# An attention and gated feed-forward kernel in split float32: order of the partial products, place of one z piece, and form of one down projection

## The chip, the cores and the metric

The kernel runs on one core of one Trainium2 chip. The metric is the device time of one execution in microseconds. Three runs are given, with their median. One execution was also taken by the hardware profiler; its rows are in microseconds from the start of its span.

## What is computed

For each of 4 batches with a sequence of 3136, a model width of 256 and 64 columns of z:

```python
scores = (1 / S) * (z @ z.T)
attn = maximum(scores, 0) ** 2
x = u * (attn @ v)
h = maximum(x @ w_in, 0)                      # w_in: 256 x 1024
conv = sum(conv_w[k] * shift(h, k) for k in range(3))   # along the sequence, padded by zeros
out = (h * sigmoid(conv)) @ w_out             # w_out: 1024 x 256
```

All arrays are float32. Each operand of a matrix product is split into a rounded part (`_hi`) and the residue of the rounding (`_lo`). A product is then three matmuls that add up in PSUM: hi by hi, and the two of a hi with a lo.

## The kernel before

**Tiling.** The 28 blocks are columns of the sequence: 7 blocks of each batch, 448 columns wide, and in the last batch three of 512, three of 448 and one of 256. Block `n` belongs to batch `n // 7`. A block's attention is 13 steps (`PAIRS`), one for each pair of 128-row tiles of the batch; the last step has a single tile of 64 rows of z. So "(6, 12)" below is block 6, step 12. Matmuls of the steady blocks use half the array: one works on the upper 64 rows and one on the lower 64, and the two run as a pair side by side (the functions with `half` in their names, and `scores` and `attend`). The functions `up` and `down` use the whole array; they serve block 27, and `down` also pairs 1 to 3 of block 26.

**Stages.** In step (n, p) PE runs: the first half of `attend(n, p)`, the up and down projections that are due, `scores` three steps ahead (`AHEAD`), the second half of `attend`, and the second half of a due down projection. ACT takes relu of the scores out of PSUM and rounds. DVE multiplies (line 873), subtracts to get residues (lines 894, 924, 955, 988), multiplies by u at the block's end (line 918), and runs two taps of the convolution (lines 934, 942) and the gate (line 948). The projections of block m run during blocks m+1 and m+2, at steps given by tables written out by hand (`USUAL`, `NARROW` for block 26, `ALONE` for block 27). The 1024 feed-forward columns are four pairs F of two tiles. `ps_s` holds scores, `ps_av` the sum over v, `ps_h` the up and `ps_y` the down projection; each has two banks and a single buffer, so the next user waits until the last one is read. Each engine runs its own instructions in order, and waits on semaphores.

**Pieces.** z, v and the weights come as pieces of 512 columns through a ring of six raw buffers (`RING`). `LATER_AT` says at which step ACT rounds each piece of the next batch, counted from the first step of the batch's last block: 0 to 12 lie in that block, and from 13 on in the next batch's first block. DVE splits the piece one step later, at the end of its step. SP issues the loads in a fixed order; a load waits until the piece six places earlier is split. SP's order around the change of batch is: v pieces 4 and 5, z piece 2, v piece 6, a store, v piece 7, z piece 3, v pieces 8, 9 and 10, then u of the next block, the z window of the block after it, and v pieces 11 and 12. v piece 10 stands six places behind z piece 2.

**Waits that matter here.** `up_half` waits before pair 0 for `x_split` (DVE's residue of x, line 924); ACT's rounding of x (line 687) comes before it and signals `x_rounded`. `down_half` and `down` wait for `gated_split` (DVE, line 955), with `gated_rounded` (ACT, line 735) ahead of it. The second half of a half-array projection waits until the first has ended (`down_turned`), since both add into the same banks. Block 26's pair 0 falls due in step (27, 12), which has a first half only. There both halves of the down projection stand back to back. `HALVED` is 1, the number of block 26's pairs that use halves. Pair 3 of block 27 is handled in two parts (`end_gated_rounded`, `end_gated_split`). After it ACT copies one output bank, DVE the other, and SP stores each.

Of the kernel before, what the change touches and what calls it, by code (L numbers as in the profile page):

```python
# [10 lines left out]
P = 128  # L11
# [3 lines left out]
FF, TAPS = 1024, 3  # L15
# [13 lines left out]
CM = MODEL // P  # L29
# [20 lines left out]
def v_tiles(k):  # L50
# [8 lines left out]
            ("z", 2): 9, ("v", 6): 14, ("v", 7): 15, ("z", 3): 16, ("v", 8): 17, ("v", 9): 18, ("v", 10): 19,  # L59
# [57 lines left out]
HALVED = sum(step < PAIRS for step in NARROW["down"])  # L117
# [3 lines left out]
def program(nc, z_win, z_all, v_all, u_win, w_all, conv_w, out):  # L121
    with ExitStack() as ctx:
# [260 lines left out]
        def _(pe):  # L383
# [110 lines left out]
            def up_half(m, F, second):  # L494

                if second:
                    pe.wait_ge(up_turned, 2 * (m * FP + F) + 2)
                else:
                    if F == 0:
                        pe.wait_ge(*split_done(place(0, "w", WIN - 1)))  # L500
                        pe.wait_ge(x_split, m + 1)
                    if m == BLOCKS - 2 and F == FP - 1:
                        pe.wait_ge(y_ready, m)
                    elif m + F > 0:
                        pe.wait_ge(h_ready, m * FT + 2 * F)
                turn = int(second)
                k = 0
                for c in range(CM):
                    for w, x in ((w_hi, x_hi), (w_hi, x_lo), (w_lo, x_hi)):
# [8 lines left out]
            def down_half(m, F, second):  # L518
# [3 lines left out]
                else:  # L522
# [5 lines left out]
                    if m == BLOCKS - 2 and F == 0:  # L528
                        pe.wait_ge(h_ready, m * FT + FT)
# [33 lines left out]
            def down(m, F):  # L563

                parts = m == BLOCKS - 1 and F == FP - 1
                if not parts:
                    pe.wait_ge(gated_split, m * FP + F + 1)
                if m == BLOCKS - 2 and F == HALVED:
                    pe.wait_ge(down_done, 2 * (m * FP + F))
                if m == BLOCKS - 1 and F == 0:  # L570
                    pe.wait_ge(h_ready, m * FT + 4)
                g_hi, g_lo = gated_parts(m, F)
                for e in range(2):
                    if parts:
                        pe.wait_ge(end_gated_split, e + 1)
                    for c in range(CM):
                        at = CM * FF + (2 * F + e) * MODEL + c * P
                        for k, (w, g) in enumerate(((w_hi, g_hi), (w_hi, g_lo), (w_lo, g_hi))):
# [3 lines left out]
                        if e == 1:  # L582
                            done.then_inc(down_done, 1)

            def middle(n, p):
# [5 lines left out]
                for m, F in due(n, p, "down"):  # L591
                    down_half(m, F, False)

            def end(n, p):

                for m, F in due(n, p, "down"):
                    down_half(m, F, True)
# [605 lines left out]
```

## Time and profile before

| what | value |
| --- | --- |
| runs | 1593.31, 1594.45, 1594.44 us |
| median | 1594.44 us |
| profiled execution | 1593.01 us |
| span of the profiled execution | 1591.2 us |
| granted TensorE clock | 1.000 over the span |
| busy: PE, DVE, ACT | 1583.9, 1390.1, 1168.6 us |
| share of the chain of work that ended last: PE, DVE, ACT | 96%, 1%, 1% |

A timeline row gives the start, the time that the merged instructions took, engine, source line, operation, output and inputs, shapes and how many were merged; in brackets stands the idle time before it and what ended that. `64*128` is a half-array matmul, `128*128` a whole one. Matmuls are pipelined, so a row's time is longer than the distance to the next start, and starts are what to compare. The chain of waits is followed back from the last instruction. The DMA view gives the size and the median time from issue to landing.

### The profile page before, as it was taken

How to read it: one execution, taken by the hardware profiler on the slowest of the kernel's cores; microseconds unless marked ns; L12 is line 12 of the kernel's file. 1: busy time of each engine (PE TensorE's matmuls, PEld its weight loads, DVE VectorE, ACT ScalarE, POOL GpSimd, SP SyncE). 2: the span in 40 equal slices, each digit the busy share in tenths (PEclk: the TensorE clock that was granted, in tenths of full speed). 3: DMA queues.
4: the chain of work that ended last, by engine and by line, in shares of the span. 5: the costliest groups of instructions: out<-in, count | busy, mean ns of one | idle time of the engine just before them, and what ended most of it. 6: DMA issues, size and time to landing. Idle time of an engine off the chain costs nothing.

```text
span 1591.2 us, 37716 instructions
## 1 busy us (share of the span) xinstructions
PE 1583.9 (100%) x15592; PEld 1564.9 (98%) x15592; DVE 1390.1 (87%) x1940; ACT 1168.6 (73%) x2008; POOL 37.4 (2%) x36
## 2 busy tenths in 40 slices
PE   9999999999999999999999999999999999999999
PEld 7999999999999999999999999999999999999998
DVE  7898888899988888889998888888999888888888
ACT  7777777687777777778786777677877667777777
POOL 6200000000000000000000000000000000000000
PEclk9999999999999999999999999999999999999999
DMA  5100000111000000011210000001210000000000
GB/s 161 39 19 18 25 19 30 53 46 58 23 21 28 30 13 19 30 53 45 65 33 14 19 30 13 19 31 54 64 51 21 14 32 14 19 32 14 16 20 31
DMA packets 29770, 53.16 MB, mean 33 GB/s; under 512 B 2720, under 2 KB 19744, under 8 KB 29600
## 3 DMA queue, kind: packets, MB, share of 16 engines
q1 hardware_dynamic: 29600, 50.76, 9.9%
q8 instruction: 124, 2.03, 0.5%
q14 instruction: 46, 0.38, 0.1%
HBM read 37.89 MB, written 12.85 MB: 32 GB/s over the span
## 4 chain that ended last, share of the span: by engine, by line
PE 96%; DVE 1%; ACT 1%; POOL 0%; issue 0%; DMA 0%; SPq 0%; ACTq 0%
PE ps_av L488 50%; PE ps_h L512 16%; PE ps_y L538 16%; PE ps_s L404 12%; POOL v_lo L1135 0%; ACT attn_hi L670 0%; DMA raw<-v_all 0%; DVE attn_lo L894 0%; ACT attn L661 0%; PE ps_s L579 0%; PE ps_s L444 0%; PE ps_s L441 0%; DVE v_lo L955 0%; DVE attn L873 0%; PE ps_s L436 0%
## 5 line engine op out<-in xcount | busy, mean ns | idle before, releaser
L661 ACT ACTIVATE attn<-ps_s 128x448 f32<-128x448 f32 (+2 forms) x650 | 318.5, 543 | 377.5 <-PE ps_s L404 376.0
L873 DVE SCALAR_TENSOR_TENSOR attn<-ps_s,attn 128x448 f32<-128x448 f32 (+2 forms) x650 | 374.9, 619 | 124.0 <-ACT attn L661 122.5
L488 PE MATMUL ps_av<-attn_hi,v_hi 64*128 64x448 f32 (+2 forms) x2740 | 450.6, 359 | 1.2 <-DVE x_sb L918 0.8
L488 PE MATMUL ps_av<-attn_hi,v_lo 64*128 64x448 f32 (+2 forms) x2740 | 450.9, 359 | 0.4 <-POOL v_lo L1135 0.2
L488 PE MATMUL ps_av<-attn_lo,v_hi 64*128 64x448 f32 (+2 forms) x2740 | 450.2, 359 | 0.5 <-DVE attn_lo L894 0.5
L894 DVE TENSOR_TENSOR attn_lo<-attn,attn_hi 128x896 fp32r<-128x896 f32 (+3 forms) x363 | 384.6, 1059 | 57.3 <-ACT attn_hi L670 32.1
L670 ACT ACTIVATE attn_hi<-attn 128x896 fp32r<-128x896 f32 (+3 forms) x363 | 335.9, 925 | 0.1
L488 PEld LDWEIGHTS ps_av<-attn_hi,v_hi 64*128 64x128 f32 x2740 | 325.6, 184 | 5.5 <-issue 2.7
L488 PEld LDWEIGHTS ps_av<-attn_hi,v_lo 64*128 64x128 f32 x2740 | 325.8, 184 | 3.8 <-POOL v_lo L1135 1.7
L488 PEld LDWEIGHTS ps_av<-attn_lo,v_hi 64*128 64x128 f32 x2740 | 326.2, 184 | 3.3 <-DVE attn_lo L894 1.1
L404 PE MATMUL ps_s<-z_mv,z_hi 64*128 64x448 f32 (+2 forms) x1296 | 274.7, 360 | 0.0
L512 PE MATMUL ps_h<-x_hi,w_hi 64*128 64x448 f32 (+1 forms) x856 | 196.0, 363 | 0.4 <-issue 0.2
L512 PE MATMUL ps_h<-x_lo,w_hi 64*128 64x448 f32 (+1 forms) x856 | 195.8, 362 | 0.0
L512 PE MATMUL ps_h<-x_hi,w_lo 64*128 64x448 f32 (+1 forms) x856 | 195.5, 362 | 0.0
L538 PE MATMUL ps_y<-g_lo,w_hi 64*128 64x448 f32 (+2 forms) x832 | 191.4, 363 | 0.0
L538 PE MATMUL ps_y<-g_hi,w_hi 64*128 64x448 f32 (+2 forms) x832 | 191.2, 363 | 0.0
L538 PE MATMUL ps_y<-g_hi,w_lo 64*128 64x448 f32 (+2 forms) x832 | 191.0, 363 | 0.0
L404 PEld LDWEIGHTS ps_s<-z_mv,z_hi 64*128 64x128 f32 x1296 | 179.4, 184 | 1.5 <-DVE attn L873 0.8
L404 PE MATMUL ps_s<-z_mv,z_lo 64*128 64x448 f32 (+2 forms) x648 | 146.6, 359 | 0.0
L934 DVE SCALAR_TENSOR_TENSOR g_sb<-h_sb,taps,g_sb 128x448 f32<-128x448 f32 (+3 forms) x218 | 141.3, 690 | 0.0
L942 DVE SCALAR_TENSOR_TENSOR g_sb<-h_sb,taps,g_sb 128x448 f32<-128x448 f32 (+3 forms) x218 | 140.3, 685 | 0.0
L721 ACT ACTIVATE g_sb<-h_sb,taps 128x448 f32<-128x448 f32 (+3 forms) x218 | 134.3, 669 | 0.0
(141 smaller groups left out, 1901.9 us busy)
## 6 DMA issues: line engine op xcount, KB each, us to landing
raw<-v_all SPq DMA_DIRECT2D x48, 256.0 KB, 2.7
u_sb<-u_win SPq DMA_DIRECT2D x24, 448.0 KB, 3.8
out<-y_sb SPq DMA_DIRECT2D x21, 448.0 KB, 2.9
z_raw<-z_win SPq DMA_DIRECT2D x24, 224.0 KB, 3.7
raw<-z_all SPq DMA_DIRECT2D x12, 256.0 KB, 3.6
raw<-w_all SPq DMA_DIRECT2D x8, 256.0 KB, 2.9
u_sb<-u_win SPq DMA_DIRECT2D x3, 512.0 KB, 3.5
out<-y_sb SPq DMA_DIRECT2D x3, 512.0 KB, 2.6
```

The costliest lines, as they stand in the source:

```text
L404: done = mm(scores_bank(n, p)[:, e, 0:WIDTHS[n]], w[rows, at:at + P], z_mv[rows, n % 2, z, 0:WIDTHS[n]], start=k == 0, stop=k == 2)
L488: done = mm(ps_av[:, c, 0:WIDTHS[n]], v[rows, j * MODEL + c * P:j * MODEL + (c + 1) * P], a[rows, 2 * slot(n, p) + e, 0:WIDTHS[n]], start= ...
L512: done = mm(pair_bank(m, F)[:, e, 0:WIDTHS[m]], w[rows, at:at + P], x[rows, c, 0:WIDTHS[m]], start=k == 0 and not second, stop=k == 3 * CM ...
L538: done = mm(ps_y[:, c, 0:outputs(m)], w[rows, at:at + P], g[rows, e, 0:outputs(m)], start=F == 0 and e == 0 and k == 0 and not second, sto ...
L661: act.activation(attn[:, slot(n, p), e, 0:WIDTHS[n]], scores_bank(n, p)[:, e, 0:WIDTHS[n]], ACT.Relu, scale=1.0 / SEQ / SEQ).then_inc(relu ...
L670: act.activation(attn_hi[:, at:at + k, 0:WIDTHS[n]], attn[:, slot(n, p), 0:k, 0:WIDTHS[n]], ACT.Copy).then_inc(attn_rounded, 1)
L721: act.activation(gated(m, f // 2)[:, f % 2, 0:outputs(m)], h_sb[:, f, 0:outputs(m)], ACT.Copy, scale=taps[:, 0, f:f + 1]).then_inc(tap0_re ...
L873: dve.scalar_tensor_tensor(a, scores_bank(n, p)[:, e, 0:WIDTHS[n]], 0.0, a, ALU.max, ALU.mult).then_inc(attn_ready, 1)
L894: dve.tensor_tensor(attn_lo[:, at:at + k, cols], attn[:, slot(n, p), 0:k, cols], attn_hi[:, at:at + k, cols].bitcast(F32), ALU.subtract).t ...
L934: dve.scalar_tensor_tensor(g, h_sb[:, f, HALO:HALO + outputs(m)], taps[:, 1, f:f + 1], g, ALU.mult, ALU.add).then_inc(tap1_ready, 1)
L942: dve.scalar_tensor_tensor(g, h_sb[:, f, 2 * HALO:2 * HALO + outputs(m)], taps[:, 2, f:f + 1], g, ALU.mult, ALU.add).then_inc(conv_ready, 1)
```

## The change

It has three parts.

1. `up_half` runs its three products in another order: w_hi by x_hi, w_lo by x_hi, w_hi by x_lo, each over both halves of the model width. Before pair 0 it waits for the rounded x, and for the residue only ahead of the third product. `down` does the same with the gated operand, and goes over both tiles within a product.
2. z piece 2 of each later batch is rounded 4 steps later: at 13, the first step of the batch's first block, in place of 9. Its split by DVE follows in the second step.
3. The down projection of block 26's pair 0 uses the whole array and stands at the end of step (27, 12). The wait of pair 1 for it is gone.

```diff
-            ("z", 2): 9, ("v", 6): 14, ("v", 7): 15, ("z", 3): 16, ("v", 8): 17, ("v", 9): 18, ("v", 10): 19,
+            ("z", 2): 13, ("v", 6): 14, ("v", 7): 15, ("z", 3): 16, ("v", 8): 17, ("v", 9): 18, ("v", 10): 19,
...
-HALVED = sum(step < PAIRS for step in NARROW["down"])
...
-                        pe.wait_ge(x_split, m + 1)
+                        pe.wait_ge(x_rounded, m + 1)
...
-                for c in range(CM):
-                    for w, x in ((w_hi, x_hi), (w_hi, x_lo), (w_lo, x_hi)):
+                for w, x in ((w_hi, x_hi), (w_lo, x_hi), (w_hi, x_lo)):
+                    if k == 2 * CM and F == 0 and not second:
+                        pe.wait_ge(x_split, m + 1)
+                    for c in range(CM):
...
             def down(m, F):
 
-                parts = m == BLOCKS - 1 and F == FP - 1
-                if not parts:
-                    pe.wait_ge(gated_split, m * FP + F + 1)
-                if m == BLOCKS - 2 and F == HALVED:
-                    pe.wait_ge(down_done, 2 * (m * FP + F))
+                if m == BLOCKS - 2 and F == 0:
+                    pe.wait_ge(y_ready, m)
+                    pe.wait_ge(h_ready, m * FT + FT)
                 if m == BLOCKS - 1 and F == 0:
                     pe.wait_ge(h_ready, m * FT + 4)
+                parts = m == BLOCKS - 1 and F == FP - 1
                 g_hi, g_lo = gated_parts(m, F)
-                for e in range(2):
-                    if parts:
-                        pe.wait_ge(end_gated_split, e + 1)
-                    for c in range(CM):
-                        at = CM * FF + (2 * F + e) * MODEL + c * P
-                        for k, (w, g) in enumerate(((w_hi, g_hi), (w_hi, g_lo), (w_lo, g_hi))):
+                for k, (w, g) in enumerate(((w_hi, g_hi), (w_lo, g_hi), (w_hi, g_lo))):
+                    for e in range(2):
+                        if parts and k != 1:
+                            pe.wait_ge(end_gated_split if k else end_gated_rounded, e + 1)
+                        if not parts and k != 1 and e == 0:
+                            pe.wait_ge(gated_split if k else gated_rounded, m * FP + F + 1)
+                        for c in range(CM):
+                            at = CM * FF + (2 * F + e) * MODEL + c * P
                             done = mm(down_bank(m)[:, c, 0:outputs(m)], w[:, at:at + P], g[:, e, 0:outputs(m)],
...
-                        if e == 1:
-                            done.then_inc(down_done, 1)
+                            if e == 1 and k == 2:
+                                done.then_inc(down_done, 1)
...
             def end(n, p):
 
                 for m, F in due(n, p, "down"):
-                    down_half(m, F, True)
+                    if m < BLOCKS - 2:
+                        down_half(m, F, True)
+                    else:
+                        down(m, F)
```

On DVE around the change from block 6 to block 7, the first of the three changes of batch. `x_sb<-ps_av,u_sb` is the product with u of block 6, the last two rows stand in step (7, 1) and (7, 2). Before:

```order
L948 TENSOR_TENSOR g_sb<-h_sb,g_sb 128x2x448 [waits gate_ready]
L988 TENSOR_TENSOR z_lo<-raw,z_hi 128x512 [waits piece_rounded]
L873 SCALAR_TENSOR_TENSOR attn<-ps_s,attn 128x448 [waits relu_ready] x2
L894 TENSOR_TENSOR attn_lo<-attn,attn_hi 128x2x448 [waits attn_rounded]
L918 TENSOR_TENSOR x_sb<-ps_av,u_sb 128x448 [waits attn_used,u_loaded]
L918 TENSOR_TENSOR x_sb<-ps_av,u_sb 128x448
...
L934 SCALAR_TENSOR_TENSOR g_sb<-h_sb,taps,g_sb 128x448 [waits tap0_ready] x2
L873 SCALAR_TENSOR_TENSOR attn<-ps_s,attn 128x448 [waits relu_ready] x2
```

The same place after the change:

```order
L952 TENSOR_TENSOR g_sb<-h_sb,g_sb 128x2x448 [waits gate_ready]
L877 SCALAR_TENSOR_TENSOR attn<-ps_s,attn 128x448 [waits relu_ready] x2
L898 TENSOR_TENSOR attn_lo<-attn,attn_hi 128x2x448 [waits attn_rounded]
L922 TENSOR_TENSOR x_sb<-ps_av,u_sb 128x448 [waits attn_used,u_loaded]
L922 TENSOR_TENSOR x_sb<-ps_av,u_sb 128x448
...
L938 SCALAR_TENSOR_TENSOR g_sb<-h_sb,taps,g_sb 128x448 [waits tap0_ready] x2
L992 TENSOR_TENSOR z_lo<-raw,z_hi 128x512 [waits piece_rounded]
L877 SCALAR_TENSOR_TENSOR attn<-ps_s,attn 128x448 [waits relu_ready] x2
```

The split of the z piece (line 988, now 992) moved from ahead of the product with u to behind the convolution of step (7, 1).

On PE at the end of the attention of block 27, the down projection of block 26's pair 0 and the start of pair 1. Its gated operand lies in the room of v by then (`v_hi`, `v_lo`). Before:

```order
L538 MATMUL ps_y<-v_hi,w_hi 128x448 [waits y_ready,h_ready,down_done,gated_split]
L538 MATMUL ps_y<-v_hi,w_hi 128x448
L538 MATMUL ps_y<-v_lo,w_hi 128x448 x2
L538 MATMUL ps_y<-v_hi,w_lo 128x448 x2
...
L538 MATMUL ps_y<-v_hi,w_hi 128x448 [waits down_turned]
L538 MATMUL ps_y<-v_hi,w_hi 128x448
...
L579 MATMUL ps_y<-v_hi,w_hi 128x448 [waits down_done,gated_split]
L579 MATMUL ps_y<-v_lo,w_hi 128x448
L579 MATMUL ps_y<-v_hi,w_lo 128x448
```

The same place after the change:

```order
L579 MATMUL ps_y<-v_hi,w_hi 128x448 [waits gated_rounded,h_ready,y_ready]
L579 MATMUL ps_y<-v_hi,w_hi 128x448 x3
L579 MATMUL ps_y<-v_hi,w_lo 128x448 x4
L579 MATMUL ps_y<-v_lo,w_hi 128x448 [waits gated_split]
L579 MATMUL ps_y<-v_lo,w_hi 128x448 x3
L579 MATMUL ps_y<-v_hi,w_hi 128x448 [waits gated_rounded]
L579 MATMUL ps_y<-v_hi,w_hi 128x448 x3
```

Twenty-four half-array matmuls with a wait in their middle and one behind them became 12 whole ones, and the four that use the residue stand last.

## Rows read from the trace of the kernel before

**Rows 1.** Page, busy time, share of the span and instructions of each engine.
```profile
PE 1583.9 (100%) x15592; PEld 1564.9 (98%) x15592; DVE 1390.1 (87%) x1940; ACT 1168.6 (73%) x2008; POOL 37.4 (2%) x36
```

**Rows 2.** Timeline of PE in a steady stretch of block 7, an up projection's halves.
```profile
390.52 0.40 PE L512 MATMUL ps_h<-x_hi,w_hi 64*128 64x448 f32 x2
390.72 0.40 PE L512 MATMUL ps_h<-x_lo,w_hi 64*128 64x448 f32 x2
```

**Rows 3.** Timeline of PE at the change from block 6 to block 7.
```profile
379.88 0.47 PE L404 MATMUL ps_s<-z_mv,z_hi 64*128 64x448 f32 x2
380.19 0.37 PE L404 MATMUL ps_s<-z_mv,z_lo 64*128 64x448 f32 x2
...
381.59 0.37 PE L538 MATMUL ps_y<-g_hi,w_lo 64*128 64x448 f32 x2
382.04 0.67 PE L488 MATMUL ps_av<-attn_hi,v_hi 64*128 64x448 f32 x4
382.52 0.60 PE L488 MATMUL ps_av<-attn_hi,v_lo 64*128 64x448 f32 x4
```

**Rows 4.** Timeline of DVE over the same stretch.
```profile
378.07 0.68 DVE L988 TENSOR_TENSOR z_lo<-raw,z_hi 128x512 fp32r<-128x512 f32 x1
...
380.74 1.15 DVE L918 TENSOR_TENSOR x_sb<-ps_av,u_sb 128x448 f32<-128x448 f32 x2
```

**Rows 5.** Timelines of DVE, PE, SP and ACT in block 7's first steps.
```profile
393.41 1.15 DVE L873 SCALAR_TENSOR_TENSOR attn<-ps_s,attn 128x448 f32<-128x448 f32 x2
...
395.92 0.40 PE L404 MATMUL ps_s<-z_mv,z_hi 64*128 64x448 f32 x2
...
368.43 10.68 SPq L333 DMA_DIRECT2D raw<-v_all  x3
...
402.15 0.98 ACT L661 ACTIVATE attn<-ps_s 128x448 f32<-128x448 f32 x2 [0.96 <-PE ps_s L404]
```

**Rows 6.** DMA view from 380 to 400 us: issues, KB each, median us to landing.
```profile
z_raw<-z_win SPq DMA_DIRECT2D x1, 224.0 KB, 4.6
```

**Rows 7.** Timelines of DVE and PE around block 0's first up projection, in block 1.
```profile
52.62 1.08 DVE L924 TENSOR_TENSOR x_lo<-x_sb,x_hi 128x896 fp32r<-128x896 f32 x1
53.62 1.15 DVE L873 SCALAR_TENSOR_TENSOR attn<-ps_y,attn 128x448 f32<-128x448 f32 x2
...
53.13 0.57 PE L488 MATMUL ps_av<-attn_lo,v_hi 64*128 64x448 f32 x4
53.85 0.47 PE L512 MATMUL ps_h<-x_hi,w_hi 64*128 64x448 f32 x2 [0.15 <-DVE x_lo L924]
```

**Rows 8.** Timelines of DVE and PE around block 26's first up projection, in block 27.
```profile
1531.55 1.08 DVE L924 TENSOR_TENSOR x_lo<-x_sb,x_hi 128x896 fp32r<-128x896 f32 x1
...
1532.06 0.43 PE L488 MATMUL ps_av<-attn_lo,v_hi 64*128 64x256 f32 x4
1532.74 0.47 PE L512 MATMUL ps_h<-x_hi,w_hi 64*128 64x448 f32 x2 [0.24 <-issue]
```

**Rows 9.** Timeline of PE, block 26's down projections of pairs 0 and 1.
```profile
1565.83 0.47 PE L538 MATMUL ps_y<-v_hi,w_hi 64*128 64x448 f32 x2
...
1567.36 0.47 PE L538 MATMUL ps_y<-v_hi,w_hi 64*128 64x448 f32 x2
...
1569.02 0.44 PE L579 MATMUL ps_y<-v_hi,w_hi 128*128 128x448 f32 x1 [0.17 <-PE ps_y L538]
...
1571.50 0.28 PE L558 MATMUL ps_h<-x_hi,w_hi 128*128 128x256 f32 x1
```

**Rows 10.** Timeline of DVE, the first tap of block 27.
```profile
1573.92 0.89 DVE L934 SCALAR_TENSOR_TENSOR attn<-h_sb,taps,attn 128x258 f32<-128x258 f32 x2 [0.42 <-ACT attn L721]
```

**Rows 11.** End of the kernel: timeline of ACT, chain of waits (PE), timeline of SP.
```profile
1585.40 0.76 ACT L834 ACTIVATE v_hi<-g_sb 128x258 fp32r<-128x258 f32 x2 [0.48 <-DVE g_sb L1081]
...
1585.08 3.15 PE ps_s L579 x24
...
1588.30 0.82 SPq L378 DMA_DIRECT2D out<-u_sb  x2
```

More of the change, by code:

```diff
@@ L527, in down_half @@
                         pe.wait_ge(y_ready, m)
-                    if m == BLOCKS - 2 and F == 0:
-                        pe.wait_ge(h_ready, m * FT + FT)
                     if m == 0:
@@ L591, in middle @@
                 for m, F in due(n, p, "down"):
-                    down_half(m, F, False)
+                    if m < BLOCKS - 2:
+                        down_half(m, F, False)
             def end(n, p):
                 for m, F in due(n, p, "down"):
-                    down_half(m, F, True)
+                    if m < BLOCKS - 2:
+                        down_half(m, F, True)
+                    else:
+                        down(m, F)
             pe.wait_ge(blank_ready, 1)
```

## The prediction

> **What bounds the kernel now.** I read the page first. TensorE (PE) is busy for 1583.9 of 1591.2 us [rows 1], so the sum is made on PE and the other engines count only where PE waits for them. The list of waits names hardly 4 us of PE idle. But matmul ends are modelled and overlap, so a short wait shows as a wider step between two starts and not as idle time. I therefore read starts. In steady running one pair of half-array matmuls (64 rows each, 448 columns) starts every 0.20 us [rows 2], through whole blocks. From block 1 to block 24 the only places where the step widens are the three changes of batch. The reader is to see in the rows where a start comes later than "previous start + 0.20 us per pair", and which engine ended something just before it. The granted clock is full over the whole span, so no time is in the clock.
>
> **The change, part by part.** No matmul, transfer or elementwise operation is added or taken away. Only order and waits change, so all the gain has to come out of late starts.
>
> *The z piece.* At the end of block 6 DVE splits the third z piece in 0.68 us right after step 10, and then runs on without a gap until the product with u (line 918, 1.15 us) starts at 380.74 and ends at 381.89 [rows 4]. PE waits for two things in that queue: the score matmuls start their second product 0.31 us after the first, where 0.20 is the pace (0.11 late), and the next block's attention starts 0.45 us after the last down projection (0.25 late), with its first four halves taking 0.48 instead of 0.40 (0.08) [rows 3]. Together 0.44 us. Consecutive rows of DVE overlap by 0.07 to 0.08 (52.62 + 1.08 = 53.70 against a next start at 53.62 [rows 7]), so the split holds the queue for 0.61 us. Without it the product with u ends at 381.28, and PE gets there at 381.79 less the 0.11 of the first wait, 381.68. So both waits go, with 0.4 us of cover. The same two late starts stand at the changes into blocks 14 and 21, the last one with 512 columns a little larger. 3 x 0.44 = 1.32, taken as 1.4 us for the wider third one; the bounds are 1.0 (only the wait for u goes) and 1.5.
>
> Where the piece goes, ACT rounds it in the first step of the new block and DVE splits it in the second, behind the convolution. That convolution ends at about 393.4, where the next product on the scores starts [rows 5]. It now starts 0.61 us later and ends at 395.2 instead of 394.56; PE asks for it at 395.92 [rows 5]. So the split is hidden there by 0.7 us of DVE lead, and costs up to its whole 0.68 us if that lead is gone. On ACT the rounding falls into one of its waits for scores, at this place over 1 us. The move also reaches SP. The load of v piece 10 reuses the z piece's buffer and waits for its split: before, three v loads took from 368.43 to 379.11, which is the end of the old split [rows 5]. Now SP stands at this load until about 394.1, and behind it are the load of u for block 7 (not needed before the block's end) and that of the z window for block 8. The window lands 4.6 us after its issue [rows 6]: 394.1 plus about 1.0 for two issues ahead plus 4.6 gives 399.7, and a share for v piece 10 running beside it makes 400 to 400.7. ACT converts the window as the last but one thing before 402.15, a start ahead of which it idled 0.96 us [rows 5]. So it may stand up to 0.3 us and takes that out of its idle time: cost 0, bound 0.3 us at each of three places.
>
> *Up projections.* The first half of pair 0 waited for the residue of x and now waits for it only after 8 of its 12 matmuls (4 pairs, 0.8 us). In the steady blocks PE did not wait here: nothing. In block 1 PE was ready at 53.13 + 0.40 = 53.53, the residue's subtraction ended at 53.70, and PE started at 53.85 [rows 7]: 0.32 late, and 0.08 more in a slow start. But the next score matmuls, 1.2 us further on, overwrite scores that DVE reads until 53.62 + 1.15 = 54.77 [rows 7]; PE would now ask at about 54.7. So part of the 0.4 turns into this next wait: I take 0.25, bounds 0.1 and 0.4. In block 27 PE was ready at 1532.06 + 0.23 = 1532.29 and started at 1532.74, with the subtraction ending at 1532.63 [rows 8]: 0.45. The next score product's operand is finished by 1533.3, PE asks at 1533.6, so it stays: 0.45, bounds 0.2 and 0.5 (DVE is nearly full there and could hold PE back later).
>
> *Block 26's first down projection whole.* As two halves of 12 matmuls it took from 1565.83 to 1569.02, 3.19 us for 12 x 0.20 = 2.40 us of work, because the second half waits until the first has drained (start at 1567.36), and pair 1 waits until the second has drained [rows 9]. The 12 whole-array matmuls of pair 1 take 2.48 us, slow first one included [rows 9]; so the whole form costs 2.40 to 2.48, and PE runs 0.7 to 0.8 us ahead from there. A rule of the Trainium skill speaks against this: "TensorE: Matmul & The Clock Gate", section on packing small matmuls, says that a weight load overlaps matmuls in flight only when the row group differs, which whole-array matmuls never offer. By its 107 ns for a load of 128 columns, 12 open loads would cost an estimated 1.3 us and the edit would lose 0.5. The row disagrees: 12 whole matmuls with 12 loads took the time of 12 pairs.
>
> Not all of the 0.75 is kept. The end of the kernel runs on DVE. It stood idle 0.42 us before 1573.92, waiting for ACT and through it for block 27's first up projection, and after that has no gap of over 0.2 us up to the end [rows 10]. So DVE takes 0.42 of PE's lead, and then is late itself.
>
> *The last down projections.* The last rounding of the gated operand ends at 1585.40 + 0.76 = 1586.16 and moves with DVE to 1585.74. Before, PE had 24 matmuls from 1585.08 on, 3.15 us, ending at 1588.23 [rows 11], because pair 2 needed its residue first. Now pair 2 starts on its rounded operand without a wait and is through by about 1585.5; then 2 matmuls of pair 3 can run, and after 1585.74 ten are left: 10 x 0.12 + 0.16 for the drain + 0.15 for the restart = 1587.25. That is 0.98 us earlier, the 0.42 included. Something is given back: both output halves now get their last product in the last two matmuls, 0.12 us apart instead of 0.36, and the two stores are issued one behind the other (0.82 us for both [rows 11]). 0.98 - 0.24 = 0.74 us, bounds 0.3 (DVE's lead is lost on the way) and 1.0.
>
> *Sum.* 1.4 + 0.25 + 0.45 + 0.74 = 2.84 us; lower bounds 1.0 + 0.1 + 0.2 + 0.3 = 1.6, less up to 0.9 for the window; upper 1.5 + 0.4 + 0.5 + 1.0 = 3.4. The profiled execution took 1593.01 us (span 1591.2 and 1.8 around it), 1.43 under the median of 1594.44. Profiled, I expect 1590.2 and a span of 1588.4; against the median 1594.44 - 2.84 = 1591.6.
>
> **The rivals.**
> (a) The gains in the last blocks are swallowed by DVE. For it: it is busy without a break after 1573.9. Against: it was PE that released it there. It would leave 1.4 + 0.25 + 0.2 = 1.85 us: 1592.6.
> (b) More is freed than the rows show: the x residue's wait and the score waits hide further slow restarts of 0.08 us. Upper bound 3.4 us and something over it: 1590.9.
> (c) The z piece's new place costs what the old one did. The window for the block after next comes late and stops ACT, which works in order, so the relu for the scores behind it is late. It decides from about 1.3 us of lateness beyond my 400 (0.96 idle and the conversion's share), and PE feels it after 1.4 us more of DVE lead. At 2 us beyond that, three times, 6.0 us are lost: 1594.44 - 2.84 + 6 = 1597.6. Some of it without reaching so far is likelier: 1593.
> (d) Slower by pace. The new order of the up projections loads other weights for each pair, where before two pairs in a row had the same w_hi columns, and walks over both halves of x within one product. All 2568 up matmuls are touched. If each took 2.4 ns more (the pace 0.205 instead of 0.20 per pair), 6.2 us would be lost, and from 1.1 ns on the gain is eaten: 1594.44 - 2.84 + 6.2 = 1597.8. Against it: attention uses new weights for every pair and runs at the same 0.40 us per four halves once started [rows 3], and the number of weight loads already equals that of matmuls.
> (e) Whole-array loads stand open, as the rule above says. Place: block 26's first down projection only; 0.5 lost instead of 0.42 to 0.75 won: about 1592.6.
> (f) The wait after 8 matmuls doesn't do what it says: if PE's queue holds all 12 back until the residue is there, 0.7 us of gain fall away: 1592.3.
>
> **How the numbers follow.** Forecast 0.68; (a) 0.09; (b) 0.06; (c) 0.06; (d) 0.04; (e) 0.02; (f) 0.05. About 0.2% (3.2 us, so 1591.25 and 1597.6) is what a measurement of this kernel can tell from no change. The forecast lies just inside that bound. With 0.4 us of doubt in the sum and as much in a median of runs that spread over 1.1 us, I give it 0.30 of its 0.68 beyond the bound; with (b) that is 0.35 for faster. Slower is (d) and the far end of (c): 0.06. The rest, 0.59, is the same. The range starts 0.9 us under (b), for the spread of the median, at 1590.0 and goes to 1593.8, over (a), (e), (f) and the near part of (c). It leaves out the far part of (c) and (d), and the tails of the spread.
>
> **What would show it.** Right: at each change of batch the starts run on at 0.20 us per pair through the product with u, and the attention of blocks 7, 14 and 21 starts without a late step; DVE's split stands in the second step of the block and the next scores are on time. ACT idles less than before ahead of the fifth step's relu and PE not at all. Block 1's first up projection starts at about 53.5 and its next scores are up to 0.15 late. Block 27's starts 0.45 earlier relative to the attention before it. From the first to the last matmul of block 26's pair 0 it takes 2.4 us with pair 1 directly behind, and DVE's 0.42 us of idle time before its first tap of block 27 is gone. The last matmul starts about 1 us earlier than the rest of the shift explains. Wrong: a pace in the up projections other than 0.20 per pair, a wait of ACT for the window, late score starts three to six steps into blocks 7, 14 and 21, or an unchanged distance from DVE's first tap of block 27 to the end of the span.

## The result and the profile after

| | before | after |
| --- | --- | --- |
| median of 13 runs each, same chip | 1593.48 us (1592.89 to 1594.56) | 1591.11 us (1589.80 to 1592.19) |
| ratio, 95% interval | | 0.9984 [0.9976, 0.9991] |
| profiled execution | 1593.01 us, span 1591.2 | 1592.19 us, span 1590.4 |
| granted TensorE clock | 1.000 | 1.000 |

The changed kernel is 0.16% faster, 2.4 us of the medians. 1591.6 was forecast, as 2.84 us under a median of before of 1594.44. Over 13 runs before has 1593.48, from which the same gain would have given 1590.6. The profiled execution of after shows only 0.8 us of the gain, because it began late: the experiments below explain this.

The page of after, busy time of each engine (of before: [rows 1]). The kernel is bound by PE as it was:

```profile
PE 1581.6 (99%) x15580; PEld 1571.3 (99%) x15580; DVE 1392.6 (88%) x1940; ACT 1168.0 (73%) x2008; POOL 37.5 (2%) x36
```

**Change of batch.** Timeline of PE and DVE in after at the change from block 6 to block 7, to be held against [rows 3] and [rows 4]:

```profile
381.13 0.42 PE L403 MATMUL ps_s<-z_mv,z_hi 64*128 64x448 f32 x2
381.33 0.42 PE L403 MATMUL ps_s<-z_mv,z_lo 64*128 64x448 f32 x2
...
382.73 0.42 PE L537 MATMUL ps_y<-g_hi,w_lo 64*128 64x448 f32 x2
382.93 0.62 PE L487 MATMUL ps_av<-attn_hi,v_hi 64*128 64x448 f32 x4
383.33 0.62 PE L487 MATMUL ps_av<-attn_hi,v_lo 64*128 64x448 f32 x4
...
381.41 1.14 DVE L922 TENSOR_TENSOR x_sb<-ps_av,u_sb 128x448 f32<-128x448 f32 x2
```

Both late starts are gone. The second score product follows after 0.20 us (0.31 before), the attention after 0.20 (0.45), and its first four halves take 0.40 (0.48).

Timelines of DVE, ACT and SP in block 7's first steps, where the z piece went, and the DMA view from 380 to 404 us ([rows 5], [rows 6]):

```profile
394.24 0.68 DVE L992 TENSOR_TENSOR z_lo<-raw,z_hi 128x512 fp32r<-128x512 f32 x1
394.84 1.15 DVE L877 SCALAR_TENSOR_TENSOR attn<-ps_s,attn 128x448 f32<-128x448 f32 x2
...
401.26 0.57 ACT L635 ACTIVATE z_mv<-z_raw 128x448 fp32r<-128x448 f32 x1
...
402.99 0.98 ACT L665 ACTIVATE attn<-ps_s 128x448 f32<-128x448 f32 x2 [0.96 <-PE ps_s L403]
...
369.72 25.56 SPq L332 DMA_DIRECT2D raw<-v_all  x3
395.32 1.06 SPq L344 DMA_DIRECT2D u_sb<-u_win  x1
396.43 0.61 SPq L348 DMA_DIRECT2D z_raw<-z_win  x1
...
z_raw<-z_win SPq DMA_DIRECT2D x1, 224.0 KB, 4.1
```

SP stands 25.56 us at three v loads, until the split has ended; it stood 10.68. The window is issued at 396.43 and lands 4.1 us later, at about 400.5. At this point the execution of after runs 0.84 us behind that of before (402.99 against 402.15 for the same relu of ACT), so on the times of before that is 399.7. ACT takes it at 401.26 without a wait and still idles 0.96 us ahead of its relu, as before.

**First up projections.** Timelines of PE and DVE around block 0's ([rows 7]), then block 26's ([rows 8]):

```profile
54.05 1.09 DVE L928 TENSOR_TENSOR x_lo<-x_sb,x_hi 128x896 fp32r<-128x896 f32 x1
55.06 1.15 DVE L877 SCALAR_TENSOR_TENSOR attn<-ps_y,attn 128x448 f32<-128x448 f32 x2
54.57 0.56 PE L487 MATMUL ps_av<-attn_lo,v_hi 64*128 64x448 f32 x4
54.97 0.56 PE L513 MATMUL ps_h<-x_hi,w_hi 64*128 64x448 f32 x4
...
55.77 0.56 PE L513 MATMUL ps_h<-x_lo,w_hi 64*128 64x448 f32 x4
56.35 0.47 PE L403 MATMUL ps_s<-z_mv,z_hi 64*128 64x448 f32 x2
```

```profile
1531.37 1.09 DVE L928 TENSOR_TENSOR x_lo<-x_sb,x_hi 128x896 fp32r<-128x896 f32 x1
1531.88 0.43 PE L487 MATMUL ps_av<-attn_lo,v_hi 64*128 64x256 f32 x4
1532.11 0.61 PE L513 MATMUL ps_h<-x_hi,w_hi 64*128 64x448 f32 x4
...
1533.31 0.34 PE L403 MATMUL ps_s<-z_mv,z_hi 64*128 64x256 f32 x2
```

Both start directly behind the attention (0.40 and 0.23 us after its last four halves' start; 0.72 and 0.68 before). In block 1 the scores then start 0.58 us after the last product where 0.40 is the pace: 0.18 is taken back by the wait for DVE's read of `ps_y`.

**Block 26's pair 0 and the end.** Timelines of PE and DVE ([rows 9], [rows 10]), then the chain of waits and the last rows of ACT, DVE and SP ([rows 11]):

```profile
1565.53 1.07 PE L579 MATMUL ps_y<-v_hi,w_hi 128*128 128x448 f32 x4
...
1567.24 0.96 PE L579 MATMUL ps_y<-v_lo,w_hi 128*128 128x448 f32 x4
1568.04 0.96 PE L579 MATMUL ps_y<-v_hi,w_hi 128*128 128x448 f32 x4
...
1570.44 0.28 PE L557 MATMUL ps_h<-x_hi,w_hi 128*128 128x256 f32 x1
...
1573.03 0.88 DVE L938 SCALAR_TENSOR_TENSOR attn<-h_sb,taps,attn 128x258 f32<-128x258 f32 x2
```

```profile
1581.01 5.79 PE ps_s L579 x48
...
1586.70 0.39 ACT L867 ACTIVATE u_sb<-ps_s 128x258 f32<-128x258 f32 x1 [1.45 <-PE ps_s L579]
1586.82 0.43 DVE L1123 COPY u_sb<-ps_s 128x258 f32<-128x258 f32 x1 [1.11 <-PE ps_s L579]
1587.12 0.83 SPq L377 DMA_DIRECT2D out<-u_sb  x2
```

Pair 0 takes 2.51 us to pair 1's start (3.19 before), block 27's up projection comes 4.91 us after pair 0's start (5.67), and DVE's 0.42 us of idle time is gone. The last 48 matmuls run in one piece.

**Where the time went.** The table gives distances between starts of PE in the profile of each kernel, in us. "Scores" are the last score product of a block's 13 steps, "first down" is the start of block 26's pair 0. "GpSimd waits" is an added wait that the last experiment explains: it makes all executions begin alike, so this pair shows the change alone.

| stage | before | after | before, GpSimd waits | after, GpSimd waits |
| --- | --- | --- | --- | --- |
| start to the attention ahead of block 0's up | 51.01 | 52.45 | 51.19 | 51.20 |
| to block 1's scores | 35.62 | 35.48 | 35.61 | 35.45 |
| block 1's to 26's scores | 1429.42 | 1427.94 | 1429.57 | 1427.90 |
| to block 26's first down | 49.77 | 49.66 | 49.67 | 49.66 |
| to the last matmul | 22.10 | 20.98 | 22.13 | 20.99 |
| to the second store | 0.77 | 1.00 | 0.77 | 1.00 |
| to the end | 2.52 | 2.89 | 2.51 | 2.42 |
| span | 1591.2 | 1590.4 | 1591.4 | 1588.6 |

### The profile page after: what moved, and what is told of

Read it like the earlier page. It is cut to its first block, busy times and chain, and to the rows that moved or that the text cites. A ratio compares the mean times of both kernels' runs of the same rounds, so it can differ in the third digit from the quotient of the medians.

```text
span 1590.4 us, 37690 instructions
## 1 busy us (share of the span) xinstructions
PE 1581.6 (99%) x15580; PEld 1571.3 (99%) x15580; DVE 1392.6 (88%) x1940; ACT 1168.0 (73%) x2008; POOL 37.5 (2%) x36
## 4 chain that ended last, share of the span: by engine, by line
PE 98%; DVE 1%; ACT 1%; POOL 0%; issue 0%; DMA 0%; SPq 0%; ACTq 0%
PE ps_av L487 51%; PE ps_h L513 16%; PE ps_y L537 16%; PE ps_s L403 12%; PE ps_y L579 1%; PE ps_s L579 0%; POOL v_lo L1139 0%; ACT attn_hi L674 0%; DMA raw<-z_all 0%; DVE attn_lo L898 0%; PE ps_s L443 0%; DVE attn L877 0%; PE ps_s L440 0%; PE ps_h L557 0%; ACT attn L665 0%
## 5 line engine op out<-in xcount | busy, mean ns | idle before, releaser
L487 PEld LDWEIGHTS ps_av<-attn_hi,v_hi 64*128 64x128 f32 x2740 | 330.8, 184 | 2.8 <-issue 1.4
L487 PEld LDWEIGHTS ps_av<-attn_hi,v_lo 64*128 64x128 f32 x2740 | 330.7, 184 | 2.5 <-POOL v_lo L1139 1.8
L487 PEld LDWEIGHTS ps_av<-attn_lo,v_hi 64*128 64x128 f32 x2740 | 330.6, 184 | 2.0 <-DVE attn_lo L898 1.2
L403 PEld LDWEIGHTS ps_s<-z_mv,z_hi 64*128 64x128 f32 x1296 | 183.7, 184 | 0.8 <-issue 0.4
L513 PE MATMUL ps_h<-x_hi,w_hi 64*128 64x448 f32 (+1 forms) x856 | 142.7, 362 | 0.0
L513 PE MATMUL ps_h<-x_hi,w_lo 64*128 64x448 f32 (+1 forms) x856 | 142.7, 362 | 0.0
L513 PE MATMUL ps_h<-x_lo,w_hi 64*128 64x448 f32 (+1 forms) x856 | 142.5, 362 | 0.0
```

The lines of the kernel that those rows point to most:

```text
L403: done = mm(scores_bank(n, p)[:, e, 0:WIDTHS[n]], w[rows, at:at + P], z_mv[rows, n % 2, z, 0:WIDTHS[n]], start=k == 0, stop=k == 2)
L487: done = mm(ps_av[:, c, 0:WIDTHS[n]], v[rows, j * MODEL + c * P:j * MODEL + (c + 1) * P], a[rows, 2 * slot(n, p) + e, 0:WIDTHS[n]], start= ...
L513: done = mm(pair_bank(m, F)[:, e, 0:WIDTHS[m]], w[rows, at:at + P], x[rows, c, 0:WIDTHS[m]], start=k == 0 and not second, stop=k == 3 * CM ...
```

## Experiments: each part alone

**The z piece alone** (before, with this line):

```diff
-            ("z", 2): 9,
+            ("z", 2): 13,
```

> Only the z piece is moved from 9 to 13; everything else as before. My theory (the split stood in DVE's queue ahead of the product with u, and nothing new waits for it at its new place): PE's late starts at the changes into blocks 7, 14 and 21 go, 0.44 to 0.56 us each, and no new ones appear in the six steps behind; 1.4 us in all between the last score of block 2 and that of block 26, ratio 0.9991. Rival (the new place costs what the old one did, through the late z window): ACT waits for the window, and PE starts late by 0.3 us or more three to six steps into those blocks; ratio 1.000. Block 1, and block 27 from its first step on, stay as before in both.

1592.19 us against 1593.49 of before, ratio 0.999 [0.9981, 0.9999]. From block 1's to block 26's scores it took 1427.88 us, 1.54 less than before. The three blocks after the changes of batch account for it: 56.63 to 56.16, 56.67 to 56.16 and 61.14 to 60.55 us, 1.57 together. All other stages together took 0.4 us less, 0.2 of it between block 26's scores and the first down. That is scatter: the kernel with the new order of `down` alone runs the same as before up to there and has 49.59 against 49.77.

**The up projections alone** (the new order, and both waits):

```diff
-                        pe.wait_ge(x_split, m + 1)
+                        pe.wait_ge(x_rounded, m + 1)
...
-                for c in range(CM):
-                    for w, x in ((w_hi, x_hi), (w_hi, x_lo), (w_lo, x_hi)):
+                for w, x in ((w_hi, x_hi), (w_lo, x_hi), (w_hi, x_lo)):
+                    if k == 2 * CM and F == 0 and not second:
+                        pe.wait_ge(x_split, m + 1)
+                    for c in range(CM):
```

> Only the order and the waits of the up projections are changed. My theory: the late start of block 0's first up projection (0.40 us) and block 26's (0.45 to 0.53) go; of the first, 0.1 to 0.3 us comes back at the next scores, which wait for DVE. Steady blocks unchanged at 0.200 us per pair. About 0.65 us in all, ratio 0.9996. Rival (the new order has another pace): the pace of an up projection's pairs differs from 0.200 by 0.002 us or more, 2.6 us per nanosecond and matmul over the 2568 matmuls. The changes of batch keep their late starts.

1592.71 us, ratio 0.9995 [0.9986, 1.0004]. To block 1's scores 35.46 us, 0.16 less. At block 26's up the late start of 0.45 us was gone, but the distance from block 26's scores to the first down was 49.53: 0.24 less than before and 0.03 less than with the z piece alone. So most of the 0.45 was given back inside block 27, which the section on the reasons takes up. From block 1's to block 6's scores, 280.45 us against 280.49: the order costs nothing in the steady blocks.

**The new order with the old wait** (as above, but still waiting for the residue ahead of everything):

```diff
-                for c in range(CM):
-                    for w, x in ((w_hi, x_hi), (w_hi, x_lo), (w_lo, x_hi)):
+                for w, x in ((w_hi, x_hi), (w_lo, x_hi), (w_hi, x_lo)):
+                    for c in range(CM):
```

> The kernel before with the new order of products in the up projections, but the wait for the residue of x left at their start. My theory (the gain there is in the wait alone): block 0's and block 26's first up projections start as late as before (0.32 and 0.45 us behind the attention), 280.5 us from the last scores of block 1 to those of block 6, no gain. Rival (the order has a pace of its own): those 280.5 us, with 20 up projections, change by 0.1 us or more, and part of the gain at block 0 or 26 is there without the earlier start.

1594.13 us in its one execution. The late starts are back: the timeline of PE and DVE at block 26's up.

```profile
1533.39 0.42 PE L488 MATMUL ps_av<-attn_lo,v_hi 64*128 64x256 f32 x4
1534.02 0.68 PE L512 MATMUL ps_h<-x_hi,w_hi 64*128 64x448 f32 x4 [0.21 <-issue]
```

0.63 us between the two starts, and 35.62 us to block 1's scores, as before. Blocks 1 to 6 took 280.47. So the whole gain of this part comes from the later wait, and the order itself has no price.

**Block 26's pair 0 whole, alone** (with the old order of products in `down`):

```diff
                 for m, F in due(n, p, "down"):
-                    down_half(m, F, True)
+                    if m < BLOCKS - 2:
+                        down_half(m, F, True)
+                    else:
+                        down(m, F)
```

> Only block 26's first down projection is done whole, with the old order of products and the old waits for the residue in the whole-array down projections. My theory: the time from its first matmul to that of pair 1 falls from 3.19 to 2.4 to 2.5 us, so PE runs 0.75 us ahead, but the end of the kernel gets only DVE's idle time of 0.42 us before its first tap of block 27: 0.3 to 0.45 us at the end, since the last projections wait for the residue as before. Rival 1 (the end is PE's): all 0.75 us reach the end. Rival 2 (whole-array weight loads stand open): the projection takes 3.7 us, and nothing is won.

1593.13 us, ratio 0.9997 [0.9989, 1.0006]. From the first down to the last matmul 21.52 us, 0.58 less than before. But in this execution the first down came 0.34 us later than before, 50.11 us behind block 26's scores, since the attention ahead of it waited for DVE. Along DVE, from the start of its last residue of attn to its first tap of block 27, the part saved 0.5 us (8.29 against 8.79), a little more than its idle time of 0.42. DVE's idle time before block 27's first tap is gone here too, and the chain of waits now runs along DVE up to the last matmuls:

```profile
1584.40 0.62 DVE v_lo L960
1585.07 3.17 PE ps_s L580 x24
```

**The new order of `down` alone** (pair 0 in halves):

```diff
-                        for k, (w, g) in enumerate(((w_hi, g_hi), (w_hi, g_lo), (w_lo, g_hi))):
+                for k, (w, g) in enumerate(((w_hi, g_hi), (w_lo, g_hi), (w_hi, g_lo))):
```

> Only the order of products in the whole-array down projections is changed (rounded operand's first), block 26's pair 0 stays in halves. My theory: block 27's pairs 2 and 3 start on the rounded operand. PE's step of 0.26 us ahead of pair 2 goes and the last matmul starts 0.4 to 0.6 us earlier relative to DVE's last chain, of which the two stores give back 0.2: 0.2 to 0.4 us at the end. DVE's 0.42 us of idle time before its first tap of block 27 stays. Rival (the residue is the bound at the end all the same): the last matmul keeps its distance of 1.3 us to the last split of the residue, and the end doesn't move.

1593.05 us, ratio 0.9997 [0.9988, 1.0006]. From the first down to the last matmul 21.72 us, 0.38 less. The late start of pair 0's second half stays, DVE waits as before, but PE is through without a break at the end. Timeline of DVE, and the chain's last piece of PE:

```profile
1573.69 0.89 DVE L934 SCALAR_TENSOR_TENSOR attn<-h_sb,taps,attn 128x258 f32<-128x258 f32 x2 [0.36 <-ACT attn L721]
...
1581.88 5.80 PE ps_s L579 x48
```

These two runs tell apart what the two halves of the last stage do. With the whole form alone DVE is the bound at the end, with the order alone it is PE. Together they give 1.12 us, somewhat more than 0.58 + 0.38 = 0.96, which fits the order removing the bound at which the whole form stops. Neither of these two kernels can be told from before by its time, nor can that with the up projections alone; what each part does is read from the stages.

## Experiments: how much room the z piece has

**One step earlier and one later** (after, with `("z", 2): 12` and with `("z", 2): 14`):

> The changed kernel with the z piece one step earlier (12): ACT rounds it in the last step of the batch's last block, behind the rounding of x, and DVE splits it in the first step of the new block. My theory (what counts is that the split is behind the product with u): the late starts into blocks 7, 14 and 21 stay away as with 13, the z window lands earlier, the time is the same as that of the changed kernel within 0.3 us. Rival (the changes of batch profit from an emptier first step): up to 0.3 us per change come back at the first up projection or at the scores of the second step.

> The changed kernel with the z piece one step later still (14, beside v piece 6), so its split by DVE and with it the load of v piece 10, of u and of the z window come about 4 us later. If SP's queue is what limits how late the piece may go: the window lands at about 404.5 where ACT asks for it at about 401.3, ACT waits about 3 us for it, and PE starts late by 0.3 to 1.5 us at the scores or the attention of step 4 or 5 of blocks 7, 14 and 21: 1 to 4 us in all, ratio about 1.001 against the kernel changed. If only DVE's load counts: no late start, the same time as the changed kernel.

At 12: 1590.42 us, ratio 0.9979 [0.9970, 0.9989]. At 14: 1590.39 us, ratio 0.9981 [0.9972, 0.9990] (before beside them: 1593.80). Neither can be told from 13. At 14 the window for the block after next does come late. Timeline of ACT, then of PE, in the kernel with 14:

```profile
402.31 0.58 ACT L635 ACTIVATE z_mv<-z_raw 128x448 fp32r<-128x448 f32 x1 [2.57 <-DMA z_raw<-z_win]
...
404.33 0.60 PE L513 MATMUL ps_h<-x_lo,w_hi 64*128 64x448 f32 x4
404.85 0.47 PE L403 MATMUL ps_s<-z_mv,z_hi 64*128 64x448 f32 x2
```

ACT stood 2.57 us, more than the 0.96 it idles there otherwise, and PE felt 0.12 us of it at 404.85 plus 0.08 in a slow start. Block 7 took 56.41 us against 56.18 in after. At the next two changes of batch ACT waited 1.58 and 1.28 us for the window, which landed 3.7 and 3.9 us after its issue instead of 4.7, and PE felt nothing of it (56.12 and 60.57). So the cost that the move was feared to have begins one step beyond the place chosen, and there it is 0.2 us in all, where 1 to 4 us were expected.

## Experiment: the last products by output half

After, with the last product of block 27's last pair done for one output half and then the other:

```diff
+                    last = parts and k == 2
-                    for e in range(2):
+                    for a in range(2):
...
-                        for c in range(CM):
+                        for i in range(CM):
+                            e, c = (i, a) if last else (a, i)
```

> The changed kernel with its last four matmuls in another order: both tiles for output half 0, then both for half 1, so half 0 is done two matmuls (0.24 us) before the end. By my step the two stores are issued one behind the other and gave back 0.23 us: the distance from the last matmul's start to the second store's issue falls from 1.00 to about 0.77 us, and 0.2 us are won, if the second tile's residue, which all four now wait for, is there in time (it was split 0.4 us before they start). Rival: the four wait for it and the last matmul starts later by what is won.

1590.80 us, ratio 0.9982 [0.9972, 0.9991]. From the last matmul to the second store 0.88 us, against 1.00 in after and 0.77 before. The first bank is free 0.12 us earlier, but SP issues both stores in one go of 0.82 us anyway. A fall to 0.77 was expected; 0.88 is half of it, and 0.1 us is below what the runs can tell.

## Experiment: why executions differ by 1.2 us

The changed kernel's runs fall into two groups with a gap between them (six from 1589.80 to 1590.65 us, seven from 1591.11 to 1592.19), and so do those of before. Of the profiled executions two began block 1 late, after (52.45 us) and the one with the old wait (52.22); all others, changed or not, at 50.8 to 51.2. The first loss is in the opening. Timelines of DVE and GpSimd (POOL) there, first before, then after:

```profile
7.85 1.63 DVE L904 TENSOR_TENSOR attn_lo<-attn,attn_hi 128x448 fp32r<-128x448 f32 x2
7.99 1.01 POOL L1142 CAST v_hi<-raw 128x512 fp32r<-128x512 f32 x1
9.08 1.56 POOL L1135 TENSOR_TENSOR v_lo<-raw,v_hi 128x512 fp32r<-128x512 f32 x1
```

```profile
8.15 2.56 DVE L908 TENSOR_TENSOR attn_lo<-attn,attn_hi 128x448 fp32r<-128x448 f32 x2
7.99 0.62 POOL L1146 CAST v_hi<-raw 128x512 fp32r<-128x512 f32 x1
8.69 1.54 POOL L1139 TENSOR_TENSOR v_lo<-raw,v_hi 128x512 fp32r<-128x512 f32 x1
```

Before, DVE's first half starts ahead of GpSimd's cast, and the cast takes 1.01 instead of 0.62 us. After, the first window landed 0.43 us later, DVE came at 8.15, behind the cast, and then its second half, from 9.01 on, stood behind GpSimd's subtraction, which ended at 10.23; DVE's half ended at 10.71, after 1.70 us (before, it took from 8.45 to 9.48, 1.03 us). In the other late execution the cast was ahead by 0.01 us (7.75 against 7.76). The Trainium skill, "SBUF — State Buffer", section "Who interferes with whom", has it that a VectorE instruction with two inputs in SBUF contends with a GpSimd instruction that reads SBUF, and that the one issued first keeps the other out altogether. The rows of DVE's two halves agree: whichever engine comes second ends about 0.48 us after the first.

The experiment makes GpSimd wait with its subtraction until DVE's second half is done. It was put into after, into after with the last products by output half, and into before; after itself was taken again beside them.

```diff
+                if g == 3:
+                    pool.wait_ge(attn_split, 1)
```

> The changed kernel once more, beside the same runs of before as the three kernels below. Theory: the times of both kernels fall into two groups about 1.1 us apart (before near 1593.1 and 1594.2, after near 1590.2 and 1591.4), which differ in the opening alone: block 1's start at about 51.0 us or at about 52.3 us. Within a group the change is worth 2.8 to 3.0 us. So this kernel's runs again lie near 1590.2 and 1591.4. Rival: the spread comes from all over the program, and the runs lie evenly between 1589.8 and 1592.2.

> After, with one wait more: GpSimd starts its second residue of v only when DVE has split the first pair's second half. Theory: the late opening comes from DVE's second split half (1.03 us in the profile of before, 1.70 in that of after) running beside GpSimd's subtraction, which in the late executions starts first (8.69 us, against 8.45 for DVE's half in before). With the wait the half takes 0.6 to 0.7 us each time, block 1 starts at 50.9 or earlier each time, and the runs form one group near 1590.0 or under, within 0.6 us, a median 0.5 to 1.0 under that of the kernel without the wait. Rival (what starts it is the first window's late landing, 0.4 us): the two groups stay. A second rival: v's second residue comes 0.4 us later and PE waits for it in the second step, and all runs are 0.4 us longer.

> The same with the last product of the last down projection done one output half after the other. Theory: last matmul to second store issue 0.88 instead of 1.00 us, nothing else moves: 0.1 us under the kernel with the wait alone, so near 1589.8. Rival: the time goes by the last packet of the last store, and it is the same.

> Before, with the same wait on GpSimd. Theory: one group near 1592.9, and the distance to the changed kernel with the wait is 2.8 to 3.0 us, the change's own worth without the opening's lottery. Rival: the groups stay, and the distance of the medians is anything from 2.4 to 3.3.

| kernel | median | lowest to highest |
| --- | --- | --- |
| before, 33 runs | 1593.15 | 1592.55 to 1594.25 (25 up to 1593.44, 8 from 1593.74) |
| after, 11 runs | 1590.59 | 1589.62 to 1591.68 (six up to 1590.59, five from 1591.35) |
| after, GpSimd waits | 1590.38 | 1589.70 to 1590.65 |
| the same, by output half | 1590.31 | 1589.81 to 1590.72 |
| before, GpSimd waits | 1593.27 | 1592.88 to 1593.64 |

The late group is gone in all three kernels with the wait. The best executions are not faster for it, against the expectation (block 1 at 50.9 or earlier, a median near 1590.0): GpSimd's subtraction now runs beside DVE's split of a z piece, which takes 1.01 instead of 0.71 us, and block 1 begins at 51.2 instead of 51.0. The timeline of after with the wait:

```profile
7.75 1.60 DVE L908 TENSOR_TENSOR attn_lo<-attn,attn_hi 128x448 fp32r<-128x448 f32 x2
7.85 1.01 POOL L1148 CAST v_hi<-raw 128x512 fp32r<-128x512 f32 x1
...
9.49 1.30 POOL L1141 TENSOR_TENSOR v_lo<-raw,v_hi 128x512 fp32r<-128x512 f32 x1 [0.63 <-DVE attn_lo L908]
10.34 1.01 DVE L992 TENSOR_TENSOR z_lo<-raw,z_hi 128x512 fp32r<-128x512 f32 x1
```

Between the two kernels with the wait stand 2.89 us of the medians and 2.8 us of the spans. That is the change without the spread of the opening. The kernel with the wait and the output halves has the lowest median of these five, though not by more than the runs scatter.

## Why the prediction held

**The z piece: right, a little small.** Forecast 1.4 us with bounds 1.0 and 1.5; the runs show 1.48 (after), 1.54 (z piece alone), 1.58 (after again) and 1.67 (the pair with the wait). Each mechanism was as told: both waits gone at each change, the split hidden in the second step, ACT idle as before (the prediction had it idle less). The window landed at 399.7 on the times of before, where 400 to 400.7 was forecast: the 399.7 of its own sum, without the share for v piece 10. The third change, with wider columns, gave 0.47 to 0.59, and the first two 0.41 to 0.56 against the 0.44 of the sum. 0.1 to 0.16 came back in block 15. The largest figure, 1.67, is not the change's alone: 0.21 of it lies in blocks 22 to 26, which took 340.98 us in before with the wait, 340.79 in before, 340.77 in after with the wait and 340.81 in after.

**Block 0's up: right, smaller.** 0.16 instead of 0.25, inside 0.1 to 0.4. The rival wait that the prediction named (DVE's read of the scores) took 0.18 and brought the slow start of 0.08 back with it.

**Block 26's up: the step failed at "so it stays: 0.45".** The late start went, 0.45 us as forecast (0.68 to 0.23 between starts), and was given back by the end of block 27. The table shows starts of score products in that block, in us from the last ones of block 26, and of the first down behind them:

| kernel | 1st behind the up | 3rd | 4th | 6th | 9th, last | first down |
| --- | --- | --- | --- | --- | --- | --- |
| before, GpSimd waits | 17.95 | 23.82 | 27.92 | 33.73 | 43.65 | 49.67 |
| after, GpSimd waits | 17.49 | 23.43 | 27.59 | 33.53 | 43.63 | 49.66 |
| difference | 0.46 | 0.39 | 0.33 | 0.20 | 0.02 | 0.01 |

The same holds for all fourteen profiled executions: the first down comes 49.53 to 49.69 us behind block 26's scores in the eight without the late start, and 49.57 to 50.11 in the six with it.

No wider step shows where it is lost. The pairs of 256 columns run slower. Timeline of PE, 12 attention pairs (24 matmuls) in before and as many in after with the wait, the first row and the one behind them:

```profile
1537.26 0.42 PE L488 MATMUL ps_av<-attn_hi,v_hi 64*128 64x256 f32 x4
...
1538.62 0.39 PE L538 MATMUL ps_y<-g_hi,w_hi 64*128 64x448 f32 x2
```

```profile
1535.37 0.40 PE L487 MATMUL ps_av<-attn_hi,v_hi 64*128 64x256 f32 x4
...
1536.78 0.37 PE L537 MATMUL ps_y<-g_hi,w_hi 64*128 64x448 f32 x2
```

Six rows of four halves, 12 pairs, take 1.36 us in one and 1.41 in the other: 113 and 118 ns a pair. Between the first and the last score product of the table, take each distance from a matmul's start to the start of the second one behind it, all of 256 columns, which is the pace of a pair. In after with the wait 220 of them are 117 to 119 ns and none 112 to 114; in before with the wait 36 and 184; in after 148 and 52; with the z piece alone none and 220. A matmul is half a pair, so 184 more at the slow pace are 184 x 2.3 ns = 0.42 us, about what was lost (0.44). What chooses the pace stays open. The eight executions without the late start have 148 to 220 at the slow pace. Of the six with it five have 0 to 54, but block 26's pair 0 whole alone has 129, so the missing restart is not the whole answer, and no run tests it by itself.

**The end: the size was right, the step to it was not.** 0.98 us was forecast to the last matmul, 1.07 to 1.14 came (1.12 in after, 1.07 in after again, 1.14 in the pair with the wait), and the stores gave back 0.23 against 0.24. But "DVE takes 0.42 and then is late itself" describes the whole form alone, whose chain ends on DVE. With the new order too, DVE's last residue ends before the third product asks for it, and PE runs its last 48 matmuls in 5.79 us without the drain (0.16) and the restart (0.15) that the sum held. The error was to carry the bound of one part into the sum of both. The prediction also says that no matmul is taken away: the whole form has 12 instructions fewer (15580 against 15592), each over twice the rows, for the same work.

**The rivals.** (a), gains in the last blocks swallowed by DVE, is out as told: the end kept its gain, and block 26's up lost its own to PE's pace, with no wait for DVE; the sum is 2.8, not 1.85. (b), hidden restarts, is a part of the z piece's surplus at most. (c), the late window, is real at 14, where it costs 0.2 us, and absent at 13. (d), pace by order, is out: 280.46 against 280.49 us over blocks 1 to 6, and 280.47 with the order alone. (e) is out as well: 12 whole-array matmuls with 12 weight loads took 2.51 us, the time of 12 pairs and one slow start, not the estimated 1.3 us more that the rule in the Trainium skill, "TensorE: Matmul & The Clock Gate", "Part 3: Packing small matmuls", would give. (f) is out by the row at 1532.11, which starts while the residue is still being made.

**Sum.** In the pair with the wait, by stages: 0.16 + 1.67 + 0.01 + 1.14 - 0.23 + 0.09 - 0.01 = 2.83 us, where 2.84 was forecast. The agreement is better than its parts and in part luck: block 26's up was 0.44 too high, block 0's 0.09, the z piece 0.27 and the end 0.17 too low, the rest is the final store. Of the z piece's 0.27, 0.21 is the scatter in blocks 22 to 26. The range was needed more for the opening: 2.4 us in the first comparison, 2.6 in the second and 2.9 without the late group are the same change. That 1591.11 lies so near the forecast of 1591.6 is luck as well: the median of three runs that it started from was 0.96 us over that of 13, and the gain of the medians was 0.5 us under the forecast one.

## What to carry to other kernels

Where an order of partial products lets the operand that is ready first run first, the gain here was that of the wait and nothing else: look for the places where the engine really starts late, and cost only those. A late start that goes is not yet a gain at the end: follow it start by start through the stages behind it before it is added. Here 0.45 us was gone 26 us later without any wait. When the runs of a kernel fall into two groups, compare within a group, or remove what makes them, before a change of 0.2% is judged.

## What the runs showed of the hardware

- The order of two engines in the opening makes a difference of 1.2 to 1.4 us at block 1. In the two late executions GpSimd's cast started 0.16 and 0.01 us ahead of DVE's first half, in before 0.14 us behind it. A DVE subtraction of 448 columns took 0.65 to 0.68 us free, 1.03 behind a GpSimd cast and 1.70 behind a GpSimd subtraction.
- Half-array pairs of 256 columns run at 113 or at 118 ns a pair, each for long stretches, most kernels at both (36 slow distances and 184 fast ones in before with the wait, 148 and 52 in after); pairs of 448 columns at 200.
- 2.57 us of ACT standing still for a transfer cost PE 0.20 us, and 1.58 or 1.28 us cost it nothing, in a kernel whose scores run three steps ahead.
